# Attention in row halves of the array, q by rows of six tokens, probabilities placed by VectorE

### What does this kernel compute?

```
kv  = einsum('bhsd,bhse->bhde', k, v)          # 4 x 8 heads, 576 tokens, width 64, float32
out = einsum('bhsd,bhde->bhse', q, kv)
out = out / sqrt(mean(out*out, -1) + 1e-6) * g_norm
x   = out by tokens: 2304 x 512
x   = sum over 4 experts of p[:, e] * (relu(x @ w1[e]) @ w2[e])     # p = probs / (sum + 1e-9), F = 1024
routed: each token to the best of 8 experts by normalised logits;
        out = gate * (relu(x @ w1[e]) @ w2[e])
```

### Which lines change?

- q is loaded like k and v: partition p holds six consecutive tokens (6 x 64 float32) of each head, in one transfer per unit, where it held two consecutive tokens of three groups, in two transfers.
- The 64x64 products are stored in both row halves of the array, and each output is a product of 64 rows by 64 columns: 12 matmuls of one row half each, in place of 6 matmuls over all rows with zero blocks. The outputs of the two row halves go to two PSUM banks. ScalarE makes all copies of the products; VectorE's two per unit are gone, and so is GpSimd's clearing of the blocks.
- Tokens stand in another order in x. The dense probabilities and the row numbers follow that order: the probabilities are loaded in pieces of six tokens on SyncE's queue behind the first unit's q (before, in 18 rows on ScalarE's queue, and transposed by TensorE), and VectorE places probabilities and row numbers by 24 small copies.

```diff
-    qs = [at(f"q{s}", [NP_, QG, 2, 2 * DH], F32, ...) for s in range(KVS)]
+    qs = [at(f"q{s}", [NP_, 2, QG, 2 * DH], F32, ...) for s in range(KVS)]
-    kvb = at("kv_blocks", [P, 2, 2, P], F32, o2 + 4608)
+    kvb = at("kv_blocks", [P, 2, 2, DH], F32, o2 + 4608)
-        k_u, v_u = seq(k), seq(v)
-        q_h = q.rearrange("b (u two) s d -> (b u) two s d", two=2).rearrange("u two (g p t) d -> u two p g (t d)", t=2, p=NP_)
+        q_u, k_u, v_u = seq(q), seq(k), seq(v)
...
 load_unit (SyncE)
-                for h in range(2):
-                    sp.dma_start(qs[s][:, :, h, :], q_h[u, h]).then_inc(q_in[s], 16)
+                sp.dma_start(qs[s][:, :, :, :].rearrange("p h g n -> p h (g n)"), q_u[u]).then_inc(q_in[s], 16)
...
+                if u == 0:
+                    with nc.allow_non_contiguous_dma(reason="rows of six tokens, once"):
+                        sp.dma_start(prow[:, :, :], probs.rearrange("(b p j) e -> p b (j e)", b=B, p=NP_)).then_inc(probs_loaded, 16)
...
 copy_in (ScalarE)
                 A(qT[:, s, :, :], qT_banks, ACT.Copy).then_inc(in_copied, 1)
-                for h in range(2):
-                    hp = slice(h * DH, (h + 1) * DH)
-                    A(kvb[hp, s, h, hp], psf[hp, KV0:KV0 + DH], ACT.Copy).then_inc(in_copied, 1)
+                A(kvb[:, s, 0, :], psf[:, KV0:KV0 + DH], ACT.Copy).then_inc(kv_copied, 1)
+                for t in range(2):
+                    A(kvb[t * DH:(t + 1) * DH, s, 1, :], psf[(1 - t) * DH:(2 - t) * DH, KV0:KV0 + DH], ACT.Copy).then_inc(kv_copied, 1)
...
 VectorE
-            def copy_kv(u, s):
-                ...
-                    V.tensor_copy(kvb[other, s, h, other], psf[hp, KV0:KV0 + DH]).then_inc(kv_copied, 1)
+            dve.wait_ge(probs_loaded, 16)
+            for from_ in range(3):
+                for to in range(4):
+                    j, t = first_of(from_, to)
+                    V.tensor_copy(pr[to * Q:(to + 1) * Q, t:TT:3, :],
+                                  prow[from_ * Q:(from_ + 1) * Q, :, :].rearrange("p b (j e) -> p (b j) e", e=E1)[:, j:2 * QG * B:4, :]).then_inc(probs_placed, 1)
...
 outputs (TensorE)
-                        to = out_bank[s][:, j * 2 * P:(j + 1) * 2 * P].rearrange("p (t h d) -> p t h d", t=2, h=2)[:, :, h, :]
-                        last = mm(to, qT[:, s, h, j * NP_:(j + 1) * NP_], kvb[:, s, h, :].rearrange("m (t d) -> m t d", t=2), start=True, stop=True)
+                        for t in range(2):
+                            tp, n = slice(t * DH, (t + 1) * DH), (2 * j + h) * DH
+                            last = mm(out_banks[s][:, t, n:n + DH], qT[tp, s, h, j * NP_:(j + 1) * NP_], kvb[tp, s, (t + h) % 2, :], start=True, stop=True)
...
 embeddings (TensorE)
-                pe.wait_ge(probs_loaded, 16)
-                for e in range(E1):
-                    last = tr(ps[:, 6, KC * E2 + e * TT:KC * E2 + (e + 1) * TT], prow[:, :].rearrange("t (p e) -> t p e", e=E1)[:, :, e], ident[0:TT, 0:TT])
```

More of the change, by code:

```diff
@@ L112, in build @@
     kv = [at(f"kv{s}", [NP_, 2, 2, KHD], F32, (o if s < 2 else kvq23) + 9216 * (s % 2)) for s in range(KVS)]
-    qs = [at(f"q{s}", [NP_, QG, 2, 2 * DH], F32, (o if s < 2 else kvq23) + 9216 * (s % 2) + 6144) for s in range(KVS)]
+    qs = [at(f"q{s}", [NP_, 2, QG, 2 * DH], F32, (o if s < 2 else kvq23) + 9216 * (s % 2) + 6144) for s in range(KVS)]
     yn = at("attn_rows", [NP_, 2, QW], F32, o + 18432)
@@ L126, in build @@
     esq = at("emb_sq", [E2, D], F32, kvq23 + 18432)
-    prow = at("probs_rows", [TT, P * E1], F32, kvq23 + 20480)
+    prow = at("probs_rows", [NP_, B, 2 * QG * E1], F32, kvq23 + 20480)
+    pid = at("ids_by_row", [NP_, B, 2 * QG], F32, kvq23 + 20480 + 4 * B * 2 * QG * E1)
     xs = at("row_tile", [P, 2, ROW], F32, o)
@@ L188, in build @@
     powers = keep("powers", [P, 2])
+    token_id = keep("token_ids", [P, TT])
+    row_number = keep("row_number", [P, 1])
     unread = keep("unread", [P, 1])
@@ L232, in build @@
         enT_cleared, lgt_done, lgt_copied = sem("enT_cleared"), sem("lgt_done"), sem("lgt_copied")
-        p_step = sem("p_step")
+        p_step, probs_placed, ids_by_row_made, ids_placed = sem("p_step"), sem("probs_placed"), sem("ids_by_row_made"), sem("ids_placed")
         w1_in, w2_in, w1_summed, w1_hi, w2_hi = sem("w1_in"), sem("w2_in"), sem("w1_summed"), sem("w1_hi_done"), sem("w2_hi_done")
@@ L278, in build @@
         qT_banks = psf[:, 0:1024].rearrange("m (h n) -> m h n", h=2)[:, :, 0:QH]
-        out_bank = [psf[0:NP_, (2 + 2 * s) * 512:(2 + 2 * s) * 512 + QW] for s in range(2)]
-        xT_bank = psf[:, 6 * 512:6 * 512 + QW].rearrange("m (g t p) -> m g p t", t=2, p=P)[:, :, 0:NP_, :]
+        HW = QW // 2
+        out_banks = [psf[0:NP_, (2 + 2 * s) * 512:(4 + 2 * s) * 512].rearrange("p (t n) -> p t n", t=2)[:, :, 0:HW] for s in range(2)]
+        xT_bank = psf[:, 6 * 512:6 * 512 + QW].rearrange("m (g t p) -> m g t p", t=2, p=P)[:, :, :, 0:NP_]
         KV0 = 512 + 320
@@ L286, in x_of @@
             b, c = u // KC, u % KC
-            return xf[:, b * SPB:(b + 1) * SPB, c, :].rearrange("m g (p t) -> m g p t", t=2)
+            return xf[:, b * SPB:(b + 1) * SPB, c, :].rearrange("m g (t p) -> m g t p", t=2)
         def x_part(t, h, d):
@@ L361, in fill_rows @@
             def fill_rows():
-                sp.wait_ge(consts_made, 9)
+                sp.wait_ge(consts_made, 8)
                 sp.dma_start(rows[0:E2 * CAP].rearrange("(e n) c -> e n c", e=E2)[:, 0:P, :].rearrange("e p c -> p e c"),
@@ L500, in _ @@
             g = nc.gpsimd
-            g.memset(kvb[:, :, :, :], 0.0).then_inc(consts_made, 1)
             g.memset(ident[:, :], 0.0).then_inc(consts_made, 1)
-            pool.wait_ge(consts_made, 2)
+            pool.wait_ge(consts_made, 1)
             g.affine_select(out=ident[:, :], in_=ident[:, :], compare_op=ALU.not_equal, fill=1.0,
@@ L512, in _ @@
             g.memset(fill[:, :], 0.0).then_inc(consts_made, 1)
-            pool.wait_ge(consts_made, 7)
+            pool.wait_ge(consts_made, 6)
             pool.wait_ge(powers_made, 2)
@@ L521, in _ @@
                 g.iota(t, pat, base=b, channel_multiplier=cm, allow_small_or_imprecise_dtypes=True).then_inc(consts_made, 1)
+            g.iota(row_number[:, :], [[0, 1]], base=0, channel_multiplier=1, allow_small_or_imprecise_dtypes=True).then_inc(consts_made, 1)
+            g.iota(pid[:, :, :], [[S, B], [1, 2 * QG]], base=0, channel_multiplier=2 * QG, allow_small_or_imprecise_dtypes=True).then_inc(ids_by_row_made, 1)
             def w1_sums(k):
@@ L585, in row_ids @@
                 pool.wait_ge(xo_lo_pool, OPS + 2 * t)
-                g.iota(acc[:, TPT * t:TPT * (t + 1), D + 1], [[P, TPT]], base=TK * t, channel_multiplier=1,
-                       allow_small_or_imprecise_dtypes=True).then_inc(ids_made, 1)
+                if t == 0:
+                    pool.wait_ge(ids_placed, 12)
+                g.tensor_copy(acc[:, TPT * t:TPT * (t + 1), D + 1], token_id[:, TPT * t:TPT * (t + 1)]).then_inc(ids_made, 1)
             def norms(b):
@@ L718, in _ @@
             act.wait_ge(emb_loaded, 16)
-            act.wait_ge(consts_made, 4)
+            act.wait_ge(consts_made, 3)
             A(esq[:, :], embs[:, :], ACT.Square, accum_out=enn[:, 0:1]).then_inc(en_norm, 1)
@@ L725, in _ @@
                 act.dma_start(gcol[DH:P, :], g_norm.rearrange("(d a) -> d a", a=1)).then_inc(gain_loaded, 16)
-                act.dma_start(prow[:, :], probs.rearrange("(t p) e -> t (p e)", p=P)).then_inc(probs_loaded, 16)
             def copy_in(u, s):
@@ L742, in square @@
                 act.wait_ge(o_done, u + 1)
-                A(sq[:, :], out_bank[s], ACT.Square).then_inc(o_squared, 1)
+                A(sq[:, :].rearrange("p (t n) -> p t n", t=2), out_banks[s], ACT.Square).then_inc(o_squared, 1)
             def root(u):
@@ L977, in _, with embedding_scale @@
             V.memset(enT[:, :, :], 0.0).then_inc(enT_cleared, 1)
[L978 to L983, removed]
-            def copy_kv(u, s):
[L987 to L991, removed]
-                    V.tensor_copy(kvb[other, s, h, other], psf[hp, KV0:KV0 + DH]).then_inc(kv_copied, 1)
+            def embedding_scale():
+                dve.wait_ge(en_norm, 2)
+                V.tensor_scalar(enn[:, 2:3], enn[:, 1:2], 1e-6, None, ALU.add).then_inc(en_step, 1)
+                dve.wait_ge(en_step, 1)
+                V.reciprocal(enn[:, 3:4], enn[:, 2:3]).then_inc(en_step, 1)
+                dve.wait_ge(en_step, 2)
+                V.tensor_scalar(embs[:, :], embs[:, :], enn[:, 3:4], None, ALU.mult).then_inc(en_step, 1)
             def sums(u):
@@ L1006, in scale @@
                     dve.wait_ge(xT_done, u - 1)
-                V.tensor_tensor(yn[:, s, :].rearrange("p (h d) -> p h d", d=DH), out_bank[s].rearrange("p (h d) -> p h d", d=DH),
-                                hsum[:, 2, :].unsqueeze(2).to_broadcast([NP_, 4 * QG, DH]), ALU.mult).then_inc(o_scaled, 1)
```

(65 more changed lines are left out.)

### What does the profiler show before the change?

How to read it: one execution, slowest core, us unless ns; L and a number is a source line. 1 busy time by engine, 2 the same in 40 slices (tenths; PEclk the granted TensorE clock), 3 DMA queues, 4 the chain that set the end, 5 groups by cost and what they waited for, 6 DMA issues and landing times.

```text
span 1089.6 us, 18707 instructions
## 1 busy us (share of the span) xinstructions
PE 1073.2 (98%) x5900; PEld 946.9 (87%) x5901; DVE 816.0 (75%) x1329; ACT 525.4 (48%) x1014; POOL 698.8 (64%) x684
## 2 busy tenths in 40 slices
PE   8999999999999999999999999999999999999997
PEld 7898999899989889888989888899887788888886
DVE  4877888887886688788895778888885566666663
ACT  4783544444444344444534453444433356565653
POOL 2497777799868788789976877777734333333321
PEclk9999999999999999999999999999999999999999
DMA  9954777778742165877852243987739939969991
GB/s 237 251 155 137 268 284 271 261 266 288 267 165 83 58 222 171 306 269 260 280 173 77 77 152 133 307 296 263 278 127 365 289 132 338 354 216 374 380 390 67
DMA packets 104306, 252.98 MB, mean 232 GB/s; under 512 B 9806, under 2 KB 49742, under 8 KB 95787
## 3 DMA queue, kind: packets, MB, share of 16 engines
q1 hardware_dynamic: 97792, 237.54, 64.3%
q0 software_dynamic: 6240, 14.47, 3.9%
q10 hardware_dynamic: 203, 0.05, 0.0%
HBM read 173.09 MB, written 79.98 MB: 232 GB/s over the span
## 4 chain that ended last, share of the span: by engine, by line
PE 88%; DVE 3%; DMA 3%; POOL 2%; SPq 2%; ACT 1%; issue 1%; POOLq 0%; DVEq 0%; ACTq 0%
PE ps L1501 29%; PE ps L1503 28%; PE ps L1502 28%; DMA q<-in_q_dram 2%; SPq L340 1%; POOL x_ops_lo L578 1%; PE ps L1580 1%; SPq L342 1%; DVE hT_lo L1078 1%; PE ps L1605 1%; DVE hT_lo L1071 0%; ACT h_by_quadrants L922 0%; DVE x_rows L1089 0%; DVE hT_lo L1076 0%; DMA dispatched_rows<-x_rows,slots 0%
## 5 line engine op out<-in xcount | busy, mean ns | idle before, releaser
L1501 PE MATMUL ps<-w_hi,hT_hi 128*128 128x512 f32 x576 | 227.1, 394 | 1.1 <-DVE x_rows L1089 0.6
L1501 PE MATMUL ps<-x_ops_hi,w_hi 128*128 128x384 f32 x672 | 225.9, 336 | 0.0
L1503 PE MATMUL ps<-w_hi,hT_lo 128*128 128x512 f32 x576 | 225.3, 391 | 0.0
L1503 PE MATMUL ps<-x_ops_hi,w_lo 128*128 128x384 f32 x672 | 225.1, 335 | 0.0
L1502 PE MATMUL ps<-w_lo,hT_hi 128*128 128x512 f32 x576 | 225.1, 391 | 0.0
L1502 PE MATMUL ps<-x_ops_lo,w_hi 128*128 128x384 f32 x672 | 224.9, 335 | 0.0
L1089 DVE SCALAR_TENSOR_TENSOR x_rows<-ps,dense_probs,x_rows 128x512 f32<-128x512 f32 x270 | 192.7, 740 | 15.5 <-PE ps L1503 15.3
L554 POOL TENSOR_TENSOR w_lo<-w_raw,w_hi 128x512 fp32r<-128x512 f32 x96 | 148.2, 1564 | 12.2 <-ACT w_hi L788 8.0
L795 ACT ACTIVATE product<-ps 128x384 f32<-128x384 f32 x48 | 23.6, 491 | 239.0 <-PE ps L1503 239.0
L1501 PEld LDWEIGHTS ps<-w_hi,hT_hi 128*128 128x128 f32 x576 | 108.2, 188 | 24.0 <-DVE x_rows L1089 2.2
L1501 PEld LDWEIGHTS ps<-x_ops_hi,w_hi 128*128 128x128 f32 x672 | 126.2, 188 | 2.2
(11 more groups left out here) (240 smaller groups left out, 2074.3 us busy)
## 6 DMA issues: line engine op xcount, KB each, us to landing
w_slots<-split_parts SPq DMA_DIRECT2D x66, 1024.0 KB, 13.6
w_raw<-in_moe_w_dram SPq DMA_DIRECT2D x96, 512.0 KB, 3.6
ahead_raw<-in_moe_w_dram SPq DMA_DIRECT2D x64, 512.0 KB, 6.9
split_parts<-ahead_hi SPq DMA_DIRECT2D x64, 512.0 KB, 4.2
split_parts<-ahead_lo SPq DMA_DIRECT2D x64, 512.0 KB, 5.7
row_tile<-dispatched_rows POOLq DMA_DIRECT2D x76, 64.0 KB, 6.0
kv<-in_k_dram SPq DMA_DIRECT2D x16, 288.0 KB, 8.2
kv<-in_v_dram SPq DMA_DIRECT2D x16, 288.0 KB, 8.7
```

Source lines behind the costliest of these rows:

```text
L1501: mm(out_, ah, bh, start=(first and m == 0), stop=False, skip_group_check=not final or not first)
L1503: last = mm(out_, al, bh, start=False, stop=(final and m == n - 1), skip_group_check=not final or not first)
```

### How long did it take before?

| what | before |
|---|---|
| median time of 3 runs (lowest to highest) | 1090.66 us (1090.12 to 1092.29) |
| time of the profiled execution, and its span | 1091.39 us, 1089.6 us |
| TensorE busy | 1073.2 us, 98% |
| VectorE, ScalarE, GpSimd busy | 816.0, 525.4, 698.8 us |
| granted TensorE clock | full speed (0.999) |
| chain that ended last, largest shares | TensorE 88%, VectorE 3%, DMA 3%, GpSimd 2% |

### What was predicted before the run?

The prediction took attention's loading and ring of copies as pacing each unit, and GpSimd's sums as setting its end. Nine units at 0.45 us gave 4.0 us, later gains being lost: 1086.7 us, range 1083.0 to 1090.8.

### Did it help?

Slower: a run takes 2.4% more time than it did.

The changed kernel took 1119.52 us (median of 6 runs, 1116.47 to 1121.60); the kernel before, in runs beside them, 1092.41 us (6 runs, 1090.12 to 1097.63). The ratio is 1.0243, with a 95% interval of 1.0224 to 1.0262: slower by 27 us, where 4 us less had been forecast. The profiled execution of the changed kernel took 1116.47 us with a span of 1114.6 us, 25.0 us more than the span before. Its mean granted TensorE clock was 0.971, where it had been 0.999.

A forecast was written before the change was run, and what follows sets the result against it.

The forecast's parts named there:

- the ring: In attention, next products wait 0.30 us behind copies; three ScalarE copies, 0.66 us in place of 0.92, shorten it by 0.25 us.
- way to the other side: Attention stays bound by loading, 512-byte packets costing no more per byte; small probability packets delay everything 2 us: 1092.7 us.
- load term: Attention's loads: about 20 ns per packet on each of 16 engines; some 6000 fewer packets save 7 us, 0.45 us a unit.
- GpSimd's sums: Begin at 49.41 us, nine units in, and set attention's end; nine units at 0.45 us give 4.0 us.

### Why was the prediction wrong?

The main cause of the 27 us is TensorE's clock. With the attention outputs in the two row halves of the array the granted clock fell to half at about 28.3 us and stayed there until 93 us, and a unit of attention took 5.90 us, where the work of one had been 3.31 us at full clock and units had followed each other every 3.5 us. At 2.4 of every 5.90 us, 64.6 us at half clock (0.029 x 2 x 1114.6) cost 26 us; the two profiled spans differ by 25.0 us. With this part alone put into the kernel before, it took 1120.53 us at a mean clock of 0.963; with this part alone taken out of the changed kernel, 1094.38 us, and the clock held. What it is in the row halves that costs the clock, and whether a wait of TensorE has to come with them, stays open.

- **The step that failed.** The prediction let TensorE's work run at the durations of before: of the outputs it says that they "may shorten too, but hide behind this ring", the ring being the copies that the next unit's products wait for. No term and no rival held the granted clock; its way to the other side was slow small packets, 1092.7 us. What the change took away, products with zero blocks over all 128 rows, looked like waste, but the clock held with it and fell without it: with the same 12 matmuls over all rows, half of them again zeros, it held too, in a kernel in which TensorE never waited in this stage. The kernel before showed full clock in all 40 slices, and it runs matmuls whose results are not used ahead of its first two units, a sign that the clock had needed care.

- **Idle time alone does not do it, but may take part.** In the changed kernel TensorE waited 1.2 us for v until 26.0 us, 2.3 us before the fall. In the kernel before with the row halves alone put in, it waited 1.3 us for q until 19.1 us, 0.5 us before the fall at 19.6 us. Up to there the row halves had run at full clock in both, from 14.0 us on in the changed kernel. The kernel before waited 1.6 us where the changed one did, and the changed kernel with the outputs put back 1.7 us, and neither lost the clock: so the fall needs the new outputs. Whether it needs the wait as well was not tried, since the two kernels that kept the clock with twelve small matmuls (over all rows, or in row halves with full-array matmuls added) had no wait longer than 0.6 us once these had begun. To stay down the clock needed no wait: from 30 to 93 us the changed kernel had none. It came back only once the first product of the dense experts, over all rows, had run at 89.45 us: a window from 93 to 94 us shows 0.92.

- **Row halves by themselves do not rule out full clock.** With four full-array matmuls ahead of each unit's outputs the clock held in all of attention, and the kernel took 1103.48 us, 16 us less than without them. The page "TensorE: Matmul & The Clock Gate" of the Trainium skill (Part 1) says that "the default state is throttled, and activity releases the throttle"; the traces agree in part, since the first matmuls of the changed kernel ran at half pace and later ones at full, but 63 us of work without a gap did not release it. Its advice against a drop, to leave no long idle gaps between bursts of matmuls (section "Why this matters for your kernels"), would not have brought the clock back here, where there were none for 63 us; whether it would have prevented the fall no run shows.

- **The load term was mis-sized.** The prediction took the lower rate in attention for a cost of 20 ns per packet and expected 7 us from 6000 packets less. In the kernel with the outputs put back, 37% fewer packets moved 12.75 MB in 50 us, against 12.51 MB before: 2%, where 12% were forecast. A packet took 62.6 ns for 869 bytes and 95.0 ns for 1397, so the cost per packet is about 9 ns, an estimate from these two. That kernel's time was 1.0008 of before (0.9986 to 1.0029), and GpSimd's sums, which were to start 4 us sooner than the 49.41 us of before, started at 50.19 us.

- **The ring of copies was not the limit.** The prediction counted on 0.25 us a unit from shorter copies of the 64x64 products, because the next products seemed to wait 0.30 us for them. The row that it read is one of TensorE's weight loads and names no copy as what ended the idle time before it, and TensorE's matmuls stood still for only 1.0 of the 30 us from 30 to 60 us (9.65, 9.80 and 9.54 of 10 us busy). The copies did get shorter, to 0.22 and 0.46 us. But a unit's four pieces of TensorE work (transposes of q, outputs, transposes of the rows, products) add up to 3.31 us before, close to the 3.5 us in which its loads arrive (885 KB at about 250 GB/s), so there was little behind the ring to win. The 3.75 us a unit that the prediction reckoned with include the waits of the first units. A kernel that added to those four pieces paid: 0.70 us more per unit with 12 matmuls over all rows made a unit 4.01 us long, 8 us over 16 units.

- **Row halves would not have paid at full clock either.** With the full-array matmuls added, where the clock held, the outputs took 1.17 in place of 1.31 us, and the transposes of the rows behind them 0.65 in place of 0.50; in sum 3.32 us a unit without the added work, against 3.31. In the changed kernel itself, before its clock fell, one unit's outputs began 3.30 us behind those of the unit before (19.64 and 22.94 us).

- **What held.** The probabilities on the other queue and the 24 placing copies of VectorE showed no price in time: 1094.38 us with all of that in and the outputs as before. The trace of that kernel shows a small one all the same: the placing copies ran until 9.7 us ahead of the first unit's copies of the products, and TensorE waited 1.2 us for these; behind that it waited for loads, as before. GpSimd's sums did set the start of the dense experts before, but in the changed kernel the chain ran through TensorE alone from 27 to 95 us.

### What carries over to other kernels?

Before matmuls are packed into fewer rows of the array, see in the profile whether the stage keeps its clock with what is left: work on zeros may be what holds it, and losing it costs the whole stage, not the part that was packed. Read the granted clock first after any change to TensorE's work; a mean of 0.971 looked small and was 25 us. And a low rate of transfers is split into cost per packet and cost per byte from two packet sizes in the same stage, not from a stage with other transfers. Where a kernel is to show why a clock was kept, let it have the waits of the one that lost it; here the added work removed them.

### What did the runs show of the hardware?

- A stream of transposes, of products that fill 64 columns of the array and of matmuls in row halves kept TensorE at 10.00 of 10 us busy at half clock for over 60 us. Busy time does not tell that the clock will come back.
- The column of the granted clock reads 1.00 from the start, though the first matmuls run at half pace. In the timeline of the changed kernel, eight matmuls of 128 columns (16 records) took 3.78 and 3.55 us; in that of the kernel before, the second such eight took 1.98 us:

```profile
1.74 3.78 PE L1443 MATMUL ps<-ident 128*128 128x128 f32 x16 [1.74 <-POOL eps L510]
...
7.95 3.55 PE L1443 MATMUL ps<-ident 128*128 128x128 f32 x16
```

```profile
7.46 1.98 PE L1428 MATMUL ps<-ident 128*128 128x128 f32 x16
```

- Twelve matmuls of 64 columns took 2.01 us over all rows and 1.17 us in alternating row halves (with the full-array matmuls added), both at full clock: 1.7 times as fast. The page "TensorEngine Tiling (Array Packing)" of the Trainium skill (Overview, Theoretical Speedup) gives up to 2x for a contraction of 64 or less; the traces agree with most of it. Six matmuls of 128 columns with zero blocks took 1.31 us, so nearly all of that gain was there without tiling.
